# One slot a group in the first transform, and another order of the first transfers

## What was changed

The seven slots of the first batch are transformed one at a time (before: slots 4 and 5 together), and five of them are folded by TensorE (two matmuls that add up in PSUM) instead of four; the other two are folded by VectorE (corner_x) as before. The end of the table dft47 is loaded ahead of the last three slots of x. w_in's last quarter is loaded ahead of the second store of a_first's first rows. a_in's first load and the store of um go ahead of w_out's first half. The store of a_first's other rows goes behind the load of e_mid. wo_hi and wo_lo become one tile, wo, laid out by halves; a_first lies where its second half will be (before: where base, h and the first g tiles are). So the wait for a_first's stores moves from VectorE, ahead of the first unit, to ScalarE, ahead of the rounding of w_out's second half.

```diff
 XBUF = 4
 PARTS = [(0, 4), (4, SLOTS)]
-FIRST_GROUPS = [(0, 1), (1, 2), (2, 3), (3, 4), (4, 6), (6, 7)]
-FOLDED_BY_PE = 4
+FIRST_GROUPS = [(c, c + 1) for c in range(SLOTS)]
+FOLDED_BY_PE = 5
 WEIGHTS = [(odd, q) for odd in (1, 0) for q in range(4)]
 WARM_UP = 2
...
-GROUP_SLOT = [0, 1, 2, 3, 4, 6]
-AM_SLOT, UT_SLOT, UM_SLOT, UV_SLOT = 5, 7, 8, 9
-FIRST_SLOT = 11
+GROUP_SLOT = [0, 1, 2, 3, 4, 5, 7]
+AM_SLOT, UT_SLOT, UM_SLOT, UV_SLOT = 6, 8, 9, 10
+FIRST_SLOT = 12
 assert len(JOBS) % 2 == 0 and UNITS % 2 == 0 and UNITS % LAG == 0
...
         sb("fill", [P, 16])
         e_hi, e_lo = sb("e_hi", [P, FF], f32r), sb("e_lo", [P, FF], f32r)
         o_hi, o_lo = sb("o_hi", [P, FF], f32r), sb("o_lo", [P, FF], f32r)
-        wo_hi, wo_lo = sb("wo_hi", [P, FB, DIM], f32r), sb("wo_lo", [P, FB, DIM], f32r)
+        with ExitStack() as early:
+            sb("wo_first", [P, 2, FB // 2, DIM], stack=early)
+            a_first = sb("a_first", [ROWS, 2, SLOTS, DIM], stack=early)
+
+        wo = sb("wo", [P, 2, 2, FB // 2, DIM], f32r)
         e_mid = sb("e_mid", [P, 8 * FB])[:, 0:FB]
         xin = sb("xin", [P, XBUF, 4, 2, P])
...
             uv_hi.append([sb(f"uv_hi{j}{s}", [P, 512], f32r)[:, 0:WIDTH[j]] for s in range(2)])
             uv_lo.append([sb(f"uv_lo{j}{s}", [P, 512], f32r)[:, 0:WIDTH[j]] for s in range(2)])
         out_sb = sb("out_sb", [P, 4, 512])
-        with ExitStack() as early:
-            a_first = sb("a_first", [ROWS, 2, SLOTS, DIM], stack=early)
         base = sb("base", [P, 2, 512])
         h = sb("h", [P, 2, 2, 512])
         g = sb("g", [P, 2, 2, 512])
...
         def job_slot(jobs, job, b):
             return ring_slot(FIRST_SLOT + LAG + jobs.index(job), b)
+        def wo_part(part, low):
+            n = FB // WO_PARTS
+            half, at = part * 2 // WO_PARTS, part % (WO_PARTS // 2) * n
+            return wo[:, half, low, at:at + n, :]
+
+        def wo_tile(f, low, w):
+            return wo[:, f * 2 // FB, low, f % (FB // 2), w]
+
         def place(r):
             return (r // FB) % TILES, r % FB, r // FB
...
             load_x(0, 0)
             sp.dma_start(dft47[:, 0:4, :], dft47_t[:, 0:4, :]).then_inc(dft47_loaded, 16)
-            for c in range(1, SLOTS):
+            for c in range(1, PARTS[0][1]):
+                load_x(0, c)
+            sp.dma_start(dft47[:, 4:6, :], dft47_t[:, 4:6, :]).then_inc(dft47_end_loaded, 16)
+            for c in range(PARTS[0][1], SLOTS):
                 load_x(0, c)
             sp.dma_start(xm[:, :, :, :], x_mid).then_inc(xm_loaded, 16)
             sp.dma_start(mid47[:, :, :, :], mid47_t).then_inc(mid47_loaded, 16)
-            sp.dma_start(dft47[:, 4:6, :], dft47_t[:, 4:6, :]).then_inc(dft47_end_loaded, 16)
             sp.dma_start(fold[:, :, :, :], fold_t).then_inc(fold_loaded, 16)
             load_win(0)
             sp.dma_start(dft64[:, :, :], dft64_t).then_inc(dft64_loaded, 16)
...
             load_win(1)
             store_a_first(slice(0, FIRST_ROWS), 0, 4)
             load_win(2)
+            load_win(3)
             store_a_first(slice(0, FIRST_ROWS), 4, SLOTS)
-            load_win(3)
-            load_wout(0)
             load_a(0, 0, stored=32)
             store_um()
-            store_a_first(slice(FIRST_ROWS, ROWS), 0, SLOTS)
+            load_wout(0)
             sp.wait_ge(um_stored, 16)
             load_mid(0, 0)
             store_w_mid()
             load_e_mid()
+            store_a_first(slice(FIRST_ROWS, ROWS), 0, SLOTS)
             load_wout(1)
             load_mid(0, 1)
             load_mid(0, 2)
...
                         dst = ring[0:ROWS, half, kind, s * n:s * n + n]
                         table = dft47_table(kind, s, int(first >= PARTS[1][0]))
                         if i < FOLDED_BY_PE:
-                            nc.tensor.matmul(dst, table, xeo[:, first:end, s, 0], start=True, stop=False)
-                            last = nc.tensor.matmul(dst, dft47[0:ROWS, 2 + s] if kind else table, xeo[:, first:end, s, 1],
+                            nc.tensor.matmul(dst, table, xeo[:, at, s, 0], start=True, stop=False)
+                            last = nc.tensor.matmul(dst, dft47[0:ROWS, 2 + s] if kind else table, xeo[:, at, s, 1],
                                                     start=False, stop=True)
                         else:
                             last = nc.tensor.matmul(dst, table,
...
             for _ in range(WARM_UP):
                 nc.tensor.matmul(ring[:, 1, 1, :], base[:, 0, 0:P], base[:, 0, :], start=True, stop=True)
             pe.wait_ge(dft47_loaded, 16)
-            for i in range(FOLDED_BY_PE):
+            for i in range(PARTS[0][1]):
                 dft47_first(i)
             pe.wait_ge(dft47_end_loaded, 16)
             dft47_first(4)
+            dft47_first(5)
             dft47_mid(AM_SLOT)
-            dft47_first(5)
+            dft47_first(6)
             pe.wait_ge(fold_loaded, 16)
             transform_weights(0)
             dft64_mid()
...
             def round_wo(part):
                 f = slice(part * FB // WO_PARTS, (part + 1) * FB // WO_PARTS)
                 act.wait_ge(wout_loaded[part * 2 // WO_PARTS], 16)
-                nc.scalar.activation(wo_hi[:, f, :], wout[:, f, :], ACT.Copy).then_inc(wo_hi_ready, 1)
+                if part >= WO_PARTS // 2:
+
+                    for kind in range(2):
+                        act.wait_ge(a_stored[kind], 48)
+                nc.scalar.activation(wo_part(part, 0), wout[:, f, :], ACT.Copy).then_inc(wo_hi_ready, 1)
             def copy_mid(to, slot):
                 half, _, _, fill = ring_slot(slot)
...
             act.wait_ge(dft47_loaded, 16)
             nc.scalar.activation(ut[0:ROWS, 0:1], dft47[0:ROWS, 0, 0:1], ACT.Silu)
-            for i in range(5):
+            for i in range(6):
                 copy_a_first(i)
             copy_mid(am[:, :, :].rearrange("p b k -> p (b k)"), AM_SLOT)
-            copy_a_first(5)
+            copy_a_first(6)
             round_eo(0)
             copy_mid(ut[:, :], UT_SLOT)
             round_eo(1)
...
             def split_wo(part):
                 f = slice(part * FB // WO_PARTS, (part + 1) * FB // WO_PARTS)
                 dve.wait_ge(wo_hi_ready, part + 1)
-                rest(wo_lo[:, f, :], wout[:, f, :], wo_hi[:, f, :]).then_inc(wo_lo_ready, 1)
+                rest(wo_part(part, 1), wout[:, f, :], wo_part(part, 0)).then_inc(wo_lo_ready, 1)
             for i, (first, end) in enumerate(FIRST_GROUPS):
                 for c in range(first, end):
...
             dve.nop().then_inc(acc_read_dve, 2)
             for a in range(2, 4):
                 dve.nop().then_inc(out_stored[a], 16)
-
-            for kind in range(2):
-                dve.wait_ge(a_stored[kind], 48)
             dve.wait_ge(e_mid_loaded, 16)
             for r in range(LAG):
                 make_h(0, r, (FIRST_SLOT + r) % 2, FIRST_SLOT + r + 1)
```

More of the change, by code:

```diff
@@ L437, in dft47_first @@
                 n = (end - first) * P
+                at = slice(first % 4, first % 4 + end - first)
                 if GROUP_SLOT[i] >= 2:
@@ L503, in layer2 @@
                         pe.wait_ge(g_hi_ready, n + 1 + SEED)
-                    nc.tensor.matmul(acc[:, a, 0:WIDTH[j]], wo_hi[:, f, w], g_hi[r % LAG][:, s, 0:WIDTH[j]],
+                    nc.tensor.matmul(acc[:, a, 0:WIDTH[j]], wo_tile(f, 0, w), g_hi[r % LAG][:, s, 0:WIDTH[j]],
                                      start=f == 0, stop=False)
-                    nc.tensor.matmul(acc[:, a, 0:WIDTH[j]], wo_lo[:, f, w], g_hi[r % LAG][:, s, 0:WIDTH[j]],
+                    nc.tensor.matmul(acc[:, a, 0:WIDTH[j]], wo_tile(f, 1, w), g_hi[r % LAG][:, s, 0:WIDTH[j]],
                                      start=False, stop=False)
@@ L509, in layer2 @@
                         pe.wait_ge(g_lo_ready, n + 1 + SEED)
-                    last = nc.tensor.matmul(acc[:, a, 0:WIDTH[j]], wo_hi[:, f, w],
+                    last = nc.tensor.matmul(acc[:, a, 0:WIDTH[j]], wo_tile(f, 0, w),
                                             g_lo[r % LAG][:, s, 0:WIDTH[j]], start=False, stop=f == FB - 1)
```

## The program it belongs to

```python
X = np.fft.fft(np.fft.fft(x, axis=1), axis=2).real      # x: (4, 3008, 256)
t = X.reshape(4 * 3008, 256)
h = t @ w_in                                            # (256, 2048)
g = h * (1.0 / (1.0 + np.exp(-h)))
out = g @ w_out                                         # (2048, 256)
```

## Where the time went without the edit

| what | value |
|---|---|
| median of 3 runs | 862.62 us (861.84 to 863.79) |
| the profiled execution's own time | 863.2 us |
| its span | 861.3 us |
| TensorE busy | 850.0 us, 99% of the span |
| VectorE, ScalarE, GpSimd busy | 436.8, 432.5, 540.5 us |
| granted TensorE clock, mean | 0.998 |
| moved by DMA | 49.14 MB, 57 GB/s over the span |
| moved by DMA from 15 to 62 us | 10.04 MB, 214 GB/s |
| moved in the first of 40 slices | 302 GB/s |
| a_in's loads, 128 KB each, over the whole run | 2.3 us from issue to landing, median of 48 |
| w_out's halves, 1 MB each | 8.0 us from issue to landing, median of 2 |
| store of a_first's other rows | 560 KB for each of the two kinds |
| first 2.5% of the span, TensorE busy | 8 tenths; nearly all others 9 or more |

### Profiler output for the unedited kernel

How to read it: one execution, slowest core, us unless ns; L and a number is a source line. 1 busy time by engine, 2 the same in 40 slices (tenths; PEclk the granted TensorE clock), 3 DMA queues, 4 the chain that set the end, 5 groups by cost and what they waited for, 6 DMA issues and landing times.

```text
span 861.3 us, 11133 instructions
## 1 busy us (share of the span) xinstructions
PE 850.0 (99%) x3848; PEld 701.3 (81%) x3848; DVE 436.8 (51%) x659; ACT 432.5 (50%) x477; POOL 540.5 (63%) x304
## 2 busy tenths in 40 slices
PE   8899999999999999999999999999999999999998
PEld 6478878788888888888888887878888888888886
DVE  5465545454555554445545544545545545455553
ACT  2465454555454454545455446445455455545543
POOL 1069978464657996755555997855556555566554
PEclk9999999999999999999999999999999999999999
DMA  8751030120014103021004202012001101000101
GB/s 302 230 163 55 25 101 3 47 75 25 1 60 150 49 6 99 1 59 62 25 1 161 74 25 87 17 35 86 25 0 52 35 1 46 1 1 9 41 0 49
DMA packets 31468, 49.14 MB, mean 57 GB/s; under 512 B 4813, under 2 KB 16221, under 8 KB 31421
## 3 DMA queue, kind: packets, MB, share of 16 engines
q1 hardware_dynamic: 31422, 48.47, 17.6%
HBM read 29.21 MB, written 19.25 MB: 56 GB/s over the span
## 4 chain that ended last, share of the span: by engine, by line
PE 94%; DMA 2%; DVE 1%; issue 1%; ACT 1%; SPq 0%; DVEq 0%; ACTq 0%
PE acc L504 20%; PE acc L510 20%; PE acc L506 20%; PE ring L473 10%; PE ring L474 10%; PE ring L475 10%; PE ring L468 2%; PE ring L428 2%; DMA xin<-x_dev 1%; DMA a_in<-a_scr 1%; PE acc L523 1%; PE ring L450 0%; DMA a_scr<-a_first 0%; SPq L250 0%; DVE wo_lo L729 0%
## 5 line engine op out<-in xcount | busy, mean ns | idle before, releaser
L383 POOL TENSOR_TENSOR g_lo<-g,g_hi 128x1024 fp32r<-128x1024 f32 (+1 forms) x192 | 454.0, 2365 | 298.7 <-ACT g_hi L646 298.6
L644 ACT ACTIVATE g<-h 128x1024 f32<-128x1024 f32 (+1 forms) x192 | 200.8, 1046 | 384.3 <-DVE h L749 384.1
L744 DVE SCALAR_TENSOR_TENSOR base<-u_mid,e_mid,ring 128x512 f32<-128x512 f32 (+1 forms) x192 | 141.4, 737 | 314.7 <-PE ring L475 314.6
L510 PE MATMUL acc<-g_lo,wo_hi 128*128 128x512 f32 (+1 forms) x768 | 297.2, 387 | 0.0
L504 PE MATMUL acc<-g_hi,wo_hi 128*128 128x512 f32 (+1 forms) x768 | 297.1, 387 | 0.0
L506 PE MATMUL acc<-g_hi,wo_lo 128*128 128x512 f32 (+1 forms) x768 | 297.0, 387 | 0.0
L646 ACT ACTIVATE g_hi<-h 128x1024 fp32r<-128x1024 f32 (+1 forms) x192 | 197.4, 1028 | 0.0
L510 PEld LDWEIGHTS acc<-g_lo,wo_hi 128*128 128x128 f32 x768 | 144.5, 188 | 28.2
L504 PEld LDWEIGHTS acc<-g_hi,wo_hi 128*128 128x128 f32 x768 | 144.6, 188 | 27.9
L506 PEld LDWEIGHTS acc<-g_hi,wo_lo 128*128 128x128 f32 x768 | 144.2, 188 | 27.9
L748 DVE TENSOR_TENSOR h<-base,ring 128x512 f32<-128x512 f32 (+1 forms) x192 | 130.2, 678 | 19.9 <-ACT g_hi L646 1.0
(11 more groups left out here) (57 smaller groups left out, 439.6 us busy)
## 6 DMA issues: line engine op xcount, KB each, us to landing
xin<-x_dev SPq DMA_DIRECT2D x28, 512.0 KB, 6.2
out_t<-out_sb SPq DMA_DIRECT2D x32, 256.0 KB, 3.5
a_in<-a_scr SPq DMA_DIRECT2D x48, 128.0 KB, 2.3
out_t<-out_sb SPq DMA_DIRECT2D x16, 241.0 KB, 3.9
a_scr<-a_out SPq DMA_DIRECT2D x6, 480.0 KB
a_scr<-a_out SPq DMA_DIRECT2D x6, 360.0 KB
win<-w_in SPq DMA_DIRECT2D x4, 512.0 KB, 5.6
wout<-w_out SPq DMA_DIRECT2D x2, 1024.0 KB, 8.0
```

The costliest lines, as they stand in the source:

```text
L383: nc.gpsimd.tensor_tensor(g_lo[r % LAG][:, :, 0:WIDTH[j]], g[:, r % 2, :, 0:WIDTH[j]], g_hi[r % LAG][:, :, 0:WIDTH[j]].bitcast(f32), ALU.s ...
L510: last = nc.tensor.matmul(acc[:, a, 0:WIDTH[j]], wo_hi[:, f, w], g_lo[r % LAG][:, s, 0:WIDTH[j]], start=False, stop=f == FB - 1)
L644: nc.scalar.activation(g[:, r % 2, :, 0:WIDTH[j]], h[:, r % 2, :, 0:WIDTH[j]], ACT.Silu)
L744: nc.vector.scalar_tensor_tensor(base[:, r % 2, w], u_mid[j][:, :], e_mid[:, f:f + 1], ring[:, half, 0, w], ALU.mult, ALU.add).then_inc(ba ...
```

## Timing with the edit

New time over old: 1.0044, so close to no change.

The changed kernel takes 866.55 us (median of 17 runs, 863.29 to 869.94), the kernel before 862.81 us beside it (17 runs). The ratio is 1.0044, 95% interval 1.0031 to 1.0058: 3.8 us slower, where 2.5 us faster was forecast.

A forecast was written before the change was run, and what follows sets the result against it. TensorE, 99% busy, was taken as the bound, so only layer 1's start could move: w_out's first half at 31.9 us plus 4.3 us gives 36.2 instead of 38.69, about 2.5 us off 862.6. Forecast 860.2 us, range 858.3 to 862.3.

The forecast's parts named there:

- From about 45 us on the change leaves its work as it was: All after the start: TensorE, 99% busy over the span, keeps its work there; only the start of layer 1 can move.
- The gain of the start: Ahead of layer 1: it begins at 36.2 us instead of 38.69, a gain of about 2.5 us.
- The sum: Start of layer 1: w_out's first half ready at 31.9 us, plus 4.3 us of rounding and uv work, makes 36.2 us.
- The last a_first copy: VectorE in the start: the copy ends near 20.3 us instead of 21.64, with a wide group out of its way.
- The store: Store of a_first's first rows: 3.1 us instead of 2.74, with w_in's last quarter ahead of it, done at 23.4 us.
- Issuing a_in: Loads of a_in behind that store: issuing takes 3.09 us, the last load 2.3 us instead of 6.36, landed near 28.8 us.
- w_out's half: First half, issued near 26.8 us instead of 22.80: 3.5 us for 1 MB plus 1.6 us on top, 31.9 us.
- Later work moves along: Behind the first unit: all later work comes earlier by the start's gain of about 2.5 us.
- The forecast's way to slower: w_out's second half, behind the other rows' store, holds ScalarE at wo_hi; TensorE waits 4.5 us: 864.6 us; chance of slower 0.09.

## Review

### Why the prediction was wrong

The forecast was 860.2 us; measured were 866.55 against 862.81 us. In the two profiled executions the span grew by 4.2 us: 2.5 us are two stalls of TensorE's instruction stream in the loop, 1.5 us the start.

**"From about 45 us on the change leaves its work as it was": the work yes, the time no. This is the main cause, 2.5 of the 4.2 us in the profiled executions.** Twice, right behind the jump back to the loop's head, TensorE stood 1.25 and 1.22 us waiting for nothing but its own next instruction. The profile counts 36 packets with 0.59 MB of instructions, 16 KB each. The single slots and the fifth fold by TensorE add 16 matmul and 16 weight-load records ahead of the loop, and with one wait 33 instructions; the matmul that comes late stands some 25 instructions behind the loop's head. With 40 more instructions ahead of the loop and nothing else changed both stalls were gone, the packets were 34, and the ratio to the kernel before fell from 1.0044 to 1.0030. With 32 more in the kernel before, the same stalls came up there, 0.94 and 1.08 us, one matmul further on, and it took 1.0020 times its time (1.0008 to 1.0031). In the traces the stalls cost 2.0 to 2.5 us. The ratios give 1.2 and 1.7 us; the first alone is not clear of noise, since the two intervals overlap. Runs of the kernel before with and without the 32 instructions, at the same mean granted clock, differ by 1.9 us (0.998) and 1.7 us (1.000) in their mean span. The Trainium skill, in "Runtime: NRT & Kernel Launch", section "Instruction fetch mechanics", says that instructions are fetched in blocks of 16 KiB, in sequence, and that a branch out of what is held stalls for a fetch. The packets' size agrees, and so do their times: at each of the four jumps with a stall the second packet behind the jump ended 1.35 to 1.55 us ahead of the late matmul. That TensorE waited for this packet is inferred from these times, since the profile ties no packet to an engine. What decides between a stall and none, beyond the counts that were tried, no run shows.

**The gain of the start, forecast at 2.5 us, was a loss of 1.5 us.** The mechanism was right: w_out's first half, now behind a_in, becomes the limit of the first unit. The sum was off term by term. The last a_first copy ended at 22.02 us, not 20.3: TensorE had idled before the second slot and ran at 0.52 of its clock from 11.0 to 14.5 us (in the four other profiled runs with the single slots, all at the full clock there, the store was issued at 20.0 to 20.6 us, as forecast). The store took 4.7 us from issue to landing, not 3.1, with two quarters of w_in issued ahead of it, at 18.3 us; a run without them there was not made. Issuing a_in took 1.76 us and not 3.09. w_out's half took 5.8 us from issue to use, not 5.1 (of which 1.6 stood on no row). 1.7 + 1.6 - 1.3 + 0.7 us make 2.7, and the first unit came at 38.99 us and not 36.2.

**A wait of TensorE was taken to cost only its length; it also cost the clock behind it.** The forecast had TensorE idle ahead of the first unit and counted nothing for it. In the changed kernel the wait of 4.49 us was followed by the granted clock at 0.50 from 39.0 to 41.5 us, and the 0.2 us by which the first unit was late became 1.4 us by the second. With ten matmuls of zeros in that wait the clock stayed at 1.00, and the ratio fell from 1.0030 (same count of instructions, empty wait) to 1.0010 (0.9998 to 1.0022): about 1.7 us in the times, as much as the stalls by the same measure. The mean granted clock was 0.996 in eight of the ten runs with the empty wait, and 1.000 in eight of the ten with the matmuls. With the new order of transfers alone, and the old groups, the kernel was 1.0013 times the one before, with the same wait and the half clock behind it.

**"Later work moves along" failed too.** In eight traces (before, after and six experiments) the last unit of the start comes 15.5 us behind the rounding of w_out's third quarter, whenever that begins: 45.70 and 61.22 us before, 47.22 and 62.74 after, 45.15 and 60.64 with the wait filled. That rounding needs w_out's second half. In the changed kernel this half landed at 47.20 us, 9.9 us behind its issue, and the rounding began at 47.22: the half clock and this load held the end of the start at the same moment, so that taking away either alone would have left the other (that is read from one trace). With the wait filled the first unit began 1.86 us sooner than before, but w_out's second half, behind 1.1 MB of stores, held ScalarE for 1.28 us, and 0.58 us of the gain were left. At the whole clock (mean 1.000) that kernel, without stalls and without a half clock, still had a mean span of 861.3 us, the kernel before 859.6 (8 and 11 runs). So with this order of transfers there was nothing to win even then; whether the late second half makes up the whole of that difference, these times do not say. The forecast's way to slower named this load and priced it at a wait of 4.5 us; in the changed kernel it shows as no wait of ScalarE, since the half clock had made ScalarE as late.

What stays open: how much the single slots bring by themselves, which was not run alone, and by how much the start could be shortened with w_out's second half ahead of the stores (0.9996, 0.9984 to 1.0007, with the wait filled too, against 1.0010 with the wait filled alone).

### What to carry to other kernels

When a change adds or removes instructions ahead of a loop that jumps back on the device, look at the first instructions behind each jump back for idle time with no releaser: where the loop's head stands in the stream of instructions can cost a microsecond a pass, and some 30 or 40 instructions more or less ahead of it made and removed the stalls here. Before a load is put behind another, follow both to what needs them first, and then to the next thing that the same engine must take in order; a gain at the first unit is kept only if the next load is there too. Price a wait of TensorE with the half clock that follows it.

### What was not expected of the hardware

A jump back that stalls or not by the count of instructions ahead of the loop: none with the kernel's own count, 0.94 to 1.25 us with 32 or 33 more, none with 73 more. The branch at the loop's end itself lasts 3.4 to 3.8 us in all eight traces where it is taken (0.08 us on the last pass, where it is not), while TensorE goes on with matmuls issued ahead of it; in the kernel before no idle time follows. Instructions that only add one to a semaphore cost TensorE some 70 ns each, by an estimate: 40 of them held it for 2.75 us. The clock of the same kernel's start differs between executions: the first slot's matmuls follow each other every 0.43 us in some and every 0.22 us in others, and where they were fast, the second slot's wait was followed by a half clock from 11.0 to 14.5 us once (0.52) and once not (1.00). And the issue of four loads of 128 KB took 3.09 us in the kernel before, with a DMA share of 0.88 (25 to 30 us), and 1.76 us in the changed one, with 0.45.
